# A gated recurrence beside a two-layer perceptron: the state kept dense, the outputs of even and odd heads in two banks

### What does this kernel compute?

```python
def _attn_ref(q, k, v, alpha):            # q, k, v, alpha: (4, 8, 768, 48) f32
    state = zeros((B, H, D, D))
    for t in range(S):
        state = alpha[:, :, t, :, None] * state + einsum('bhd,bhe->bhde', k[:, :, t], v[:, :, t])
        y[:, :, t] = einsum('bhd,bhde->bhe', q[:, :, t], state)
    return y
# then x = y as (B, S, 384);  x + relu(layer_norm(x) * g @ w_ch1) @ w_ch2        (hidden size 1536)
# then u = x + real(fft over both axes);  u + relu(layer_norm(u) @ w2_ch1) @ w2_ch2
```

### What does the change do?

The state has 48 columns for each pair of heads, without the zero blocks, so each of VectorE's and ScalarE's operations on it covers all 112 partitions at once. The carried part becomes one product per head and half chunk, with 48 rows and 48 columns, where it was one per pair, with 112 rows and 96 columns. Outputs of even heads go to one bank and those of odd heads to another; ScalarE copies them out in two operations. Within and carried parts are both in the slot that held the carried part, with a wait between them (`y_begun`) and, outside the first unit, one for `u_read`, since the second bank is the one that the increments used. The identity products of the opening ahead of the transposes of the rows go from 71 (22, 10, 9, 4 and 26) to 40 (22, 4, 5, 1 and 8). VectorE's order in units 0 to 2 is changed.

```diff
-ONE[1].scores, ONE[1].within, ONE[1].carried, ONE[1].range_slot = (4, 8), (5, 9), (6, 9), 7
-ONE[2].scores, ONE[2].within, ONE[2].carried = (3, 6), (4, 7), (5, 8)
-ONE[2].q_slots, ONE[2].k_slots = {0: 0, 2: 1}, {1: 0, 4: 1}
-ONE[2].next_slot, ONE[2].range_slot = 8, 1
+ONE[1].scores, ONE[1].increments, ONE[1].outputs, ONE[1].range_slot = (4, 7), (5, 8), (6, 9), 7
+ONE[2].scores, ONE[2].increments, ONE[2].outputs = (4, 7), (5, 8), (6, 9)
+ONE[2].q_slots, ONE[2].k_slots = {3: 1}, {2: 0, 5: 1}
+ONE[2].next_k_slot, ONE[2].next_q_slot, ONE[2].range_slot = 7, None, 1
...
-ONE[2].next_k_slot = ONE[3].next_k_slot = JH - 1
-ONE[2].next_q_slot, ONE[3].q_slots = None, {1: 1, 3: 2}
+ONE[3].q_slots = ONE[4].q_slots = {1: 1, 3: 2}
+ONE[3].next_k_slot, ONE[3].next_q_slot, ONE[3].rows_slot = 10, None, 8
...
-            state = sb1("state", [R, 5, PAIRS, 2, D])
+            state = sb1("state", [R, 5, PAIRS, D])
...
-        def y_bank(u):
-            return bank[BY] if u.first() else bank[BSC]
+        def y_bank(u, two):
+            if u.first():
+                return (bank[BY], m.acc[1])[two]
+            return (bank[BSC], bank[BY])[two]
...
-                for two, rows in enumerate(HR):
-                    op = act.activation(state[rows, MIDDLE, :, two, :], of_pairs(bank[BKU][rows, 0:PAIRS * D]), ACT.Copy)
-                op.then_inc(first_half, 1)
+                act.activation(state[:, MIDDLE, :, :], of_pairs(bank[BKU][0:R, 0:PAIRS * D]),
+                               ACT.Copy).then_inc(first_half, 1)
...
-                act.activation(x_rows(u)(c), y_bank(u)[:, 0:DM], ACT.Copy).then_inc(x_ready, 1)
+                to = x_rows(u)(c).rearrange("p (h two d) -> p two h d", two=2, d=D)
+                for two in range(2):
+                    op = act.activation(to[:, two, :, :], of_pairs(y_bank(u, two)[:, 0:PAIRS * D]), ACT.Copy)
+                op.then_inc(x_ready, 1)
...
-                for two, rows in enumerate(HR):
-                    op = dve.tensor_tensor(middle[rows, :, two, :], added(bank[BKU], rows), held[rows, :, two, :], ALU.add)
-                op.then_inc(half_ready, 1)
-                dve.wait_ge(half_ready, g + 1)
+                dve.tensor_tensor(middle, added(bank[BKU]), state[:, u.state_slot(c), :, :],
+                                  ALU.add).then_inc(half_ready, 1)
+                dve.wait_ge(half_ready, g)
...
-                for two, rows in enumerate(HR):
-                    op = dve.tensor_tensor(state_sum[rows, :, :], added(second_bank(u), rows), middle[rows, :, two, :],
-                                           ALU.add)
-                op.then_inc(u_read, 1)
+                dve.tensor_tensor(state_sum[:, :, :], added(second_bank(u)), middle, ALU.add).then_inc(u_read, 1)
                 dve.wait_ge(u_read, g + 1)
-                for two, rows in enumerate(HR):
-                    op = dve.tensor_tensor(to[rows, :, two, :], state_sum[rows, :, :], decay(u, c, rows), ALU.mult)
-                op.then_inc(s_ready, 1)
+                dve.tensor_tensor(state[:, u.state_slot(c + 1), :, :], state_sum[:, :, :], decay(u, c),
+                                  ALU.mult).then_inc(s_ready, 1)
...
             def side_one(u, following, slot):
-                if u.n == 2 and slot in (0, 2):
-                    bound_chunk(UT + 1 + slot // 2)
+                if u.n == 2 and slot == 1:
+                    scale_q(u, 0)
+                if u.n == 2 and slot == 3:
+                    bound_chunk(UT + 2)
...
                 if j == 6:
+                    prepare_k(u, 1)
                     split.low(dve, ONE_W[7])
+                if j == 7:
                     split.low(dve, ONE_W[8])
-                    prepare_k(u, 1)
+                    mask(u, 1)
                 if j == 8:
                     split.low(dve, ONE_W[9])
                     split.low(dve, ONE_W[10])
-                    mask(u, 1)
+                    next_state(u, 1)
                 if j == 9:
-                    next_state(u, 1)
                     split.low(dve, ONE_W[11])
                     final_statistics(u)
...
+                if j == JH - 1:
+                    bound_chunk(UT + 1)
+                    scan_forward(ONE[2], 0)
...
+            for j in range(JH):
+                m.dve_low(dve, ONE[0], j)
+                side_zero(j)
+            m.dve_low(dve, ONE[1], 0)
+            m.dve_residual(dve, ONE[0], x_rows(ONE[0]))
+            side_of(1)(0)
...
-            def outputs_within(u, c):
-                s, g, y = u.slot(c), u.base + c, y_bank(u)
+            def outputs(u, c):
+                s, g = u.slot(c), u.base + c
                 wait_v(u, c)
                 pe.wait_ge(sc_masked, 2 * g + 2)
                 if u.first() and c > 0:
                     pe.wait_ge(x_ready, g)
+                if not u.first():
+                    pe.wait_ge(u_read, g + 1)
                 for h in range(PAIRS):
                     for two in range(2):
                         cols = slice((2 * h + two) * D, (2 * h + two + 1) * D)
                         for i, sub in enumerate(SUBS):
-                            pe.matmul(y[sub, cols], probs[two][sub, h, :], v_in[sub, s, cols],
-                                      start=h == two == 0, stop=u.new(c) and i == 0 and h == PAIRS - 1 and two == 1)
-
-            def outputs_carried(u, c):
-                s, g, y = u.slot(c), u.base + c, y_bank(u)
-                pe.wait_ge(half_ready, g + 1)
+                            op = pe.matmul(y_bank(u, two)[sub, h * D:(h + 1) * D], probs[two][sub, h, :],
+                                           v_in[sub, s, cols], start=h == 0,
+                                           stop=u.new(c) and i == 0 and h == PAIRS - 1)
+                op.then_inc(y_begun, 1)
+                pe.wait_ge(*((half_ready, g) if g else (first_half, 1)))
+                pe.wait_ge(y_begun, g + 1)
                 for h in range(PAIRS):
                     for i, sub in enumerate(SUBS):
                         if i == 0 and u.new(c):
                             continue
-                        op = pe.matmul(y[sub, h * 2 * D:(h + 1) * 2 * D], q_mul[:, s, h, sub],
-                                       state[:, (u.state_slot(c), MIDDLE)[i], h, :, :].rearrange("p two e -> p (two e)"),
-                                       start=False, stop=h == PAIRS - 1)
+                        for two in range(2):
+                            op = pe.matmul(y_bank(u, two)[sub, h * D:(h + 1) * D], q_mul[HR[two], s, h, sub],
+                                           state[HR[two], (u.state_slot(c), MIDDLE)[i], h, :],
+                                           start=False, stop=h == PAIRS - 1)
                 op.then_inc(y_summed, 1)
...
-            keep_clock(22)
+            keep_clock(22, second_bank(ONE[0]), (0, PAIRS * D - P))
             transpose_k(ONE[0], 0)
             scores(ONE[0], 0)
             first_increments()
-            keep_clock(10)
-            outputs_within(ONE[0], 0)
-            outputs_carried(ONE[0], 0)
-            keep_clock(9)
+            keep_clock(4)
+            outputs(ONE[0], 0)
+            keep_clock(5)
             transpose_k(ONE[0], 1)
             scores(ONE[0], 1)
             increments(ONE[0], 1)
-            keep_clock(4)
-            outputs_within(ONE[0], 1)
-            outputs_carried(ONE[0], 1)
-            keep_clock(26)
+            keep_clock(1)
+            outputs(ONE[0], 1)
+            keep_clock(8)
```

More of the change, by code:

```diff
@@ L51, in __init__ @@
         self.cols = size * P
-        self.scores, self.within, self.carried = (0, 3, 6), (1, 4, 7), (2, 5, 8)
+        self.scores, self.increments, self.outputs = (0, 3, 6), (1, 4, 7), (2, 5, 8)
         self.q_slots, self.k_slots = {3: 2}, {2: 1, 5: 2}
@@ L382, in pipeline @@
         s_ready = sem("s_ready")
+        y_begun = sem("y_begun")
         y_summed = sem("y_summed")
@@ L623, in _ @@
                                pattern=[[1, SUB]], channel_multiplier=-1).then_inc(causal_done, 1)
-            pool.memset(state[:, :, :, :, :], 0.0).then_inc(s_ready, 1)
+            pool.memset(state[:, :, :, :], 0.0).then_inc(s_ready, 1)
             pool.wait_ge(consts_done, 4)
@@ L668, in token_by_token @@
                 else:
-                    before = state[:, u.state_slot(0), :, :, :]
-                    step(pool.tensor_tensor(step_state[:, :, :], before[:, :, 0, :], before[:, :, 1, :], ALU.add))
+                    step(pool.memset(step_state[32:ODD, :, :], 0.0))
+                    for rows in HR:
+                        step(pool.tensor_copy(step_state[rows, :, :], state[rows, u.state_slot(0), :, :]))
                 with pool.Fori(0, u.size) as c, pool.Fori(0, P) as p:
@@ L699, in token_by_token @@
                 if not u.last(u.size - 1):
-                    for two in range(2):
-                        step(pool.tensor_tensor(state[:, u.state_slot(u.size), :, two, :], step_state[:, :, :],
```

(63 more changed lines are left out.)

### What does the profiler show before the change?

One profiled execution on the slowest core, in us unless ns is written; L12 is line 12 of the kernel. 1 busy time (PEld: TensorE's weight loads), 2 busy tenths in 40 slices (PEclk: granted clock), 3 DMA queues, 4 the chain that ended last, 5 costly groups with the idle time before them and its releaser, 6 DMA issues.

```text
span 785.0 us, 16648 instructions
## 1 busy us (share of the span) xinstructions
PE 771.0 (98%) x6858; PEld 745.0 (95%) x6858; DVE 472.0 (60%) x1097; ACT 218.0 (28%) x430; POOL 55.9 (7%) x110
## 2 busy tenths in 40 slices
PE   8999989899999999999999999999999999999998
PEld 8988889899999999999999999999999999999998
DVE  6798687867676676767486865337544564342422
ACT  3453123232322312323243332212221222111211
POOL 1000000000000000000003200210012000300000
PEclk9999999999999999999999999999999999999999
DMA  9151404141041320432223511130003000000000
GB/s 250 59 176 47 125 32 128 41 107 32 32 113 56 95 82 31 128 123 66 97 71 106 206 46 51 36 101 31 1 31 101 31 0 30 0 0 31 1 31 30
DMA packets 29826, 54.08 MB, mean 69 GB/s; under 512 B 1916, under 2 KB 24700, under 8 KB 29756
## 3 DMA queue, kind: packets, MB, share of 16 engines
q1 hardware_dynamic: 29756, 53.10, 21.7%
HBM read 43.65 MB, written 13.37 MB: 73 GB/s over the span
## 4 chain that ended last, share of the span: by engine, by line
PE 83%; DVE 9%; issue 6%; ACT 1%; POOL 0%; DMA 0%; POOLq 0%; DVEq 0%; ACTq 0%
PE h L97 13%; PE h L99 11%; PE h L98 11%; PE acc L99 11%; PE acc L97 11%; PE acc L98 11%; PE side_bank L1437 2%; PE side_bank L1447 2%; PE side_bank L1456 2%; PE side_bank L98 2%; PE side_bank L99 2%; PE side_bank L1389 1%; PE side_bank L97 1%; DVE F_inv L980 1%; DVE F L967 1%
## 5 line engine op out<-in xcount | busy, mean ns | idle before, releaser
L171 DVE SCALAR_TENSOR_TENSOR hT_low<-h,hT_high 128x384 fp32r<-128x384 f32 (+1 forms) x204 | 108.3, 531 | 171.8 <-ACT hT_high L166 171.2
L97 PE MATMUL h<-xnT_high,w_high 128*128 128x384 f32 (+1 forms) x612 | 208.3, 340 | 1.7 <-DVE hT_low L171 1.4
L166 ACT ACTIVATE hT_high<-h 128x384 fp32r<-128x384 f32 (+1 forms) x204 | 96.7, 474 | 375.8 <-PE h L99 375.6
L99 PE MATMUL h<-xnT_high,w_low 128*128 128x384 f32 (+1 forms) x612 | 199.6, 326 | 0.0
L98 PE MATMUL h<-xnT_low,w_high 128*128 128x384 f32 (+1 forms) x612 | 199.2, 325 | 0.0
L97 PE MATMUL acc<-w_high,hT_high 128*128 128x384 f32 x576 | 194.2, 337 | 0.1
L99 PE MATMUL acc<-w_high,hT_low 128*128 128x384 f32 x576 | 193.0, 335 | 0.0
L98 PE MATMUL acc<-w_low,hT_high 128*128 128x384 f32 x576 | 192.6, 334 | 0.0
L97 PEld LDWEIGHTS h<-xnT_high,w_high 128*128 128x128 f32 x612 | 115.1, 188 | 7.9 <-DVE hT_low L171 1.7
L98 PEld LDWEIGHTS h<-xnT_low,w_high 128*128 128x128 f32 x612 | 115.3, 188 | 0.0
L99 PEld LDWEIGHTS h<-xnT_high,w_low 128*128 128x128 f32 x612 | 115.0, 188 | 0.0
(11 more groups left out here) (128 smaller groups left out, 791.1 us busy)
## 6 DMA issues: line engine op xcount, KB each, us to landing
stage<-w_dram SPq DMA_DIRECT2D x24, 384.0 KB, 3.4
x_scratch<-x_unit SPq DMA_DIRECT2D x8, 576.0 KB, 3.5
a_in<-alpha_dram SPq DMA_DIRECT2D x6, 672.0 KB, 5.1
q_in<-q_dram SPq DMA_DIRECT2D x6, 672.0 KB, 7.0
k_in<-k_dram SPq DMA_DIRECT2D x6, 672.0 KB, 5.5
v_in<-v_dram SPq DMA_DIRECT2D x6, 576.0 KB, 4.2
xb<-x_scratch SPq DMA_DIRECT2D x4, 576.0 KB, 4.2
xb<-x_turned SPq DMA_DIRECT2D x4, 576.0 KB, 6.3
```

Of the source, the lines that this page charges most:

```text
L97: pe.matmul(out, wh, xh, start=start, stop=False)
L99: return pe.matmul(out, wl, xh, start=False, stop=stop)
L166: act.activation(self.hT[0][:, j % H_SLOTS, 0:u.cols], self.hps[j % H_BANKS][:, 0:u.cols], ACT.Relu).then_inc(self.h_high, 1)
L171: dve.scalar_tensor_tensor(out=self.hT[1][:, j % H_SLOTS, 0:u.cols], in0=self.hps[j % H_BANKS][:, 0:u.cols], scalar=0.0, in1=self.hT[0][:, ...
```

### What were the times without the change?

| | |
|---|---|
| median of three runs | 786.51 us (786.49 to 788.02) |
| the profiled execution's own time, its span | 786.5 us, 785.0 us |
| TensorE matmul busy, share of the span | 771.0 us, 98% |
| VectorE busy, share of the span | 472.0 us, 60% |
| TensorE and VectorE busy, 0 to 10 us | 8.01 us, 5.90 us of 10 |
| the same, 10 to 32 us | 20.84 us, 13.69 us of 22 |
| the same, 32 to 63 us | 30.10 us, 29.07 us of 31 |
| the same, 63 to 95 us | 30.05 us, 22.81 us of 32 |
| the same, 95 to 130 us | 32.68 us, 28.42 us of 35 |
| the same, 130 to 400 us | 267.99 us, 186.33 us of 270 |
| granted TensorE clock in all of these stretches | 1.00 |

### What did the forecast say?

TensorE was taken to bound the kernel nearly everywhere, except in the opening (its own identity products on the path) and units 0 to 2 (waiting for VectorE). 6.5 + 2 + 0.5 = 9 us less gave 777.5 us, range 773 to 782.

### Did it help?

Faster: a run takes 0.73% less time than it did.

The changed kernel takes 781.05 us (median; 780.88 to 781.69), the kernel before 786.52 (786.49 to 788.02). The ratio is 0.9927, with a 95% interval of 0.991 to 0.9944: 5.5 us less. The forecast was 777.5 with a range of 773 to 782. The profiled execution's span is 779.4 us, where it was 785.0.

A forecast was written before the change was run, and what follows sets the result against it.

The forecast's parts named there:

- the three terms: Opening 6.5 us less, units 0 to 2 2 us less, full units 0.5 us less; sum 9 us less.
- The opening: Before unit 0: 31 identity products fewer free 7.2 us of TensorE; perceptron starts at 24.5 to 26 us, 6.5 less.
- Units 0 to 2: New order and about 1.1 us less state work per chunk cut TensorE's waits for keys (4.3 us): 2 us less.
- Full units: Chunks beside full units: carried part 0.25 us less, drain wait about 0.2 more; 0.5 us less over 22, give or take 3.
- the way to the other side: Drain wait, late bank cost 0.5 us/chunk above savings (12 us); falling clock eats opening's gain; near 790 us; slower: 0.07.
- the number of visits stays three per chunk: Beside full units: visits to TensorE remain three per chunk; no cost was given for them.

### Why was the prediction right in its total, and in which steps it was not?

The forecast was 9 us less, and 5.5 were measured. The time lies in the range, but none of the three terms had its size right, and one came out with the other sign; the gain that was missed in the opening and in the full units was partly made up by the units between, which is luck.

**The opening: forecast 6.5 us less, measured 2.9.** The step said that with 31 identity products fewer TensorE would run on, and the perceptron would start at 24.5 to 26 us. The order of events was right: TensorE's own identity products had stood on the path, and with their old counts put back in the changed kernel the perceptron started at 30.89 us, 2.0 us later than with the new ones (by the medians, that kernel took 1.3 us more). What failed is the tacit assumption that nothing else would come up. TensorE reached the second chunk's increments at 17.2 us, 3.1 us earlier than before, while the DMA engines were full (a share of 1.07), and stood still from 17.5 to 19.1 us; then its granted clock was 0.50, 1.2 GHz, from 20.1 to 26.9 us. That the loads brought the standstill was shown from two sides. With the weights and the third chunk loaded later, the DMA share was 0.05, the standstill was gone, and the instruction queue's packet ran 3.6 us earlier. With seven identity products more ahead of that place, TensorE arrived later, the standstill was under 0.5 us, the clock stayed at 1.00, the perceptron started at 26.46 us and the kernel took 778.58 us. That TensorE stood still for its own instructions is inferred: in three kernels it went on 1.70 to 1.74 us behind the end of the same packet of the instruction queue. In the opening, then, some 2.4 of the missing 3.6 us went to the standstill and the clock; the rest was a start forecast too early, which no run takes apart.

The Trainium skill, page "Runtime: NRT & Kernel Launch", section "Instruction fetch mechanics", says that an engine's sequencer fetches its next block of 16 KiB through a DMA queue of its own while it works through the current one, and that the cost of a block's boundary is mostly hidden. By that rule, the traces agree on the queue and the size of the packet; hidden it was in the kernel before, but not in the changed one, if the standstill of 1.60 us is the wait for that block.

The forecast had named a falling clock as the way to the other side, and priced it there, but not in the likely case. The page "TensorE: Matmul & The Clock Gate" of the Trainium skill, section "What's actually happening", has two levels, 1.2 and 2.4 GHz, set by how busy the array was. On the levels the traces agree, as only 1.00 and 0.50 are granted here. What exactly the clock fell after stays open. It did not fall with the standstill bridged, nor with the later loads, though TensorE there waited 2.05 us in one piece for the normalised rows.

**Units 0 to 2: forecast 2 us less; measured 3.7, and 1.0 more in unit 3.** The step said that VectorE's new order and shorter state work would take away part of TensorE's 4.3 us of waits for keys. The mechanism was right and the size too small: 0.5 us of that wait was left. VectorE's new order is the larger cause. Put alone into the kernel before, it took 781.7 us in the two executions whose clock stayed at 1.000, 4.8 less than that kernel's 786.5, and left 2.5 us of waits for keys. In the changed kernel the shorter state work is needed as well, since the outputs now wait for VectorE's sum: with the state work in six operations again instead of three, it had 3.7 us more waits for VectorE's sum and keys, and took 782.71 us against 781.05. The 1.0 us of unit 3 wasn't in the sum: the forecast put all 4.3 us of the waits for keys in units 0 to 2, but 1.3 of them stood in unit 3.

**Full units: forecast 0.5 us less, measured 2.1 more in four units, 0.17 us a chunk.** The forecast counted 0.25 us less for a carried part in four quadrants (0.21 from start to start) and 0.2 us more for the wait ahead of it (0.23). These were about right and cancel; over 22 chunks they would have made 1.1 us less, of which the forecast counted 0.5. The failed step is "the number of visits stays three per chunk", with nothing priced for it. The number stayed, but what stands beside what did not: before, the increments ran straight into the part from within, 0.39 us from start to start; alone in their slot they hold up the perceptron's next tile, 0.50 us. The kernel before with nothing changed but this slot took 789.25 us instead of 786.45, and 50.52 us instead of 50.09 in a full unit, where the changed kernel takes 50.60. So the slot is 0.43 of the 0.51 us that a full unit lost, 1.7 of the 2.1 us; the rest isn't explained. It also took 1.1 us in units 0 to 3, whose gain of 4.7 us is what is left after it.

The main cause of the measured outcome is thus that TensorE waits less for VectorE in units 0 to 3, 4.7 us less net: VectorE's new order brings the most of it (4.8 us by itself in the kernel before), and the shorter state work keeps it. The opening adds 2.9 us in the profiled executions, 2.0 of them by fewer identity products and 0.9 without them, mostly by a first carried part that no longer waits 0.80 us for VectorE's queue. The full units after them give 2.1 us back, 1.7 of them by the outputs' new slot.

### What carries over to other kernels?

Idle work that only fills time also sets when real work arrives somewhere. Take it out, and ask what the engine will reach early: here it was a stretch in which TensorE stood still while 1.6 MB of loads ran, and seven cheap products put back were worth 2.5 us. Where small products are interleaved with large ones, price the neighbours from start to start, and not each group's own length: a group that moves to another slot can cost 0.14 us without getting longer. A sum of terms that lands in its range says little of the terms; the start of one tile in every unit shows each of them. A profile is one execution: compare its time and its clock with the others before a difference of an us is read from it.

### What did the runs show of the hardware that was not expected?

- TensorE can stand still between two products that wait for nothing: 1.60 us in the changed kernel and 1.33 in the one with the state work in halves, both ending near 19 us, with the DMA engines at a share of 1.07 and 1.06. With that share at 0.05, there was none. The end came 1.70 to 1.74 us behind the end of a 16 KB packet of the instruction queue, in three kernels.
- The granted clock fell to 0.50 also far from any opening, for 3.4 us from 82.5 us with the state work in halves, and from 116.1 us with the new order alone. Within the stretch TensorE was busy nearly all the time; not long before it stood a wait of 1.4 us for VectorE's sum in the one and of 1.5 us for keys in the other. The kernel before has a wait of 1.5 us for keys too, and kept its clock in the profiled execution; two of its seven executions in the same measurement had a mean clock of 0.998 and took 788.0 us instead of 786.5.
- VectorE's operations on 112 partitions last as long as those on 48: 0.35 to 0.36 us for 192 columns either way, so the dense state halves the time by halving the count.
